# A tile of the second mixture between the two mixtures, and TensorE's operands at multiples of 256 bytes

### What is the reference?

```python
# q, k, v: (4, 8, 576, 64), causal, with a decay from cumsum(log f)
x = attention(q, k, v, f)                 # 2304 tokens x 512
def mixture(x, logits, w1, w2):           # 8 experts, 512 -> 1024 -> 512
    e = argmax(logits, axis=1)
    gate = softmax(logits)[arange(N), e]
    for i in range(8):
        m = e == i
        out[m] = gate[m, None] * (maximum(x[m] @ w1[i], 0) @ w2[i])
    return out
x = mixture(x, normed(x) @ normed(expert_emb).T / tau, w1a, w2a)
return mixture(x, x @ w_gate, w1b, w2b)
```

### What was edited?

The first 128 places of the second mixture's expert 0 are kept for tokens that the first mixture's experts 0 to 3 handled. When the routing of expert 3's last tile is entered, `reserve` raises that expert's running count to 128 if it is smaller; the places skipped stay empty. That column of the table is read while the first mixture still runs (`ent_first`), and its rows are gathered as the tile after the first mixture's last one. This "crossing tile" has the routing of the last tile's result woven into its matmuls. Results of the first mixture go back into `x1`, in place of the rows that they came from, and `y1` is gone. The crossing tile's result has buffers of its own. Tables have room for 19 tiles an expert rather than 18, expert 0 has at least 2 tiles in both mixtures, and warm-up matmuls are placed differently. Besides, tensors that TensorE reads begin at multiples of 256 bytes (some at 64) where all began at multiples of 32.

```diff
-            return ctx.enter_context(nc.sbuf_tensor(name, shape, dt))
+            return ctx.enter_context(nc.sbuf_tensor(name, shape, dt, align_bytes=align))
...
-        whi0 = sb("whi0", [P, CH, CW], F32R)
+        whi0 = sb("whi0", [P, CH, CW], F32R, align=LINE)
...
-        kA = [asb(f"kA{a}", [2 * D, SP_], F32R) for a in range(3)]
+        kA = [asb(f"kA{a}", [2 * D, SP_], F32R, align=LINE) for a in range(3)]
...
-        hT_hi = sb("hT_hi", [P, FF], F32R)
+        hT_hi = sb("hT_hi", [P, FF], F32R, align=LINE)
...
+            def reserve(ep):
+                used = rt_rk[0:1, 0:1]
+                link(dve.tensor_tensor(room[:], used, floors[0:1, bass.ds(ep, 1)], ALU.max))
+                link(dve.tensor_tensor(room[:], room[:], used, ALU.subtract))
+                link(dve.tensor_tensor(scum[1][0:1, 0:1], scum[1][0:1, 0:1], room[:], ALU.add))
...
+            def crossing_tile():
+                n = tile.get()
+                weights_ready(E + 1)
+                pe.wait_ge(x_hi, n)
+                pe.wait_ge(x_lo, n)
+                for wi, (x, w) in enumerate(((xT_hi, whi), (xT_hi, wlo), (xT_lo, whi))):
+                    for c in range(DC):
+                        if (wi, c) == (1, 2):
+                            pe.wait_ge(y_ready, tile.get(1, 1))
+                            turn_rows(y_s, yT_ps).then_inc(r_turned, 1)
+                        mm = pe.matmul(h_ps[0], x[:, c * P:(c + 1) * P], w1_sl(w[0], c, 0, 512),
+                                       start=(wi == 0 and c == 0), stop=(wi == 2 and c == DC - 1))
...
+                pe.wait_ge(rT_ready, tile.get(1, 1))
+                pe.wait_ge(ent_done[1], tile.get(1, 1))
+                logits(wg_s, rt_lg).then_inc(logits_done, 1)
...
+                        if (wi, c) == (2, 1):
+                            pe.wait_ge(oh_done, tile.get(1, B))
+                            ranks1().then_inc(rank_done, 1)
...
+                        if hf == 1 and wi == 0:
+                            pe.wait_ge(ent_done[1], tile.get(1, 2))
+                            counts(1)
+                        mm = second_layer(0, hf, wi)
...
+            crossing_tile()
+            pe.wait_ge(tiles_done, 2)
+            warm_up(WARM_UP + WARM_UP // 4)
+            pe.wait_ge(xg_in, tile.get(16))
+            turn_rows(xg, x_ps).then_inc(x_turned, 1)
+            warm_up(WARM_UP // 4)
+            rest_loop(pe, 1, functools.partial(tile_body, b=0, m=1))
...
+                for c in range(1, CH):
+                    if c == 4:
+                        act.wait_ge(ent_out, tile.get(16, 32))
+                        load_table(act, 1, 0, 0, cross_tab_in)
+                    split_hi(1, c, E + 2)
...
+            def crossing_tile():
+                n = tile.get()
+                take_entry()
+                route_choose(n, one_rt)
+                route_enter(tile.get(1, B), tile.get(16, 16), one_rk, one_ent)
+                low_half(0, n)
+                low_half(1, n)
+                count_tiles(1)
+                for c in range(0, 2):
+                    split_lo(1, c, E + 2)
+                keep_y(1, n)
...
+            rows_of(1, ent_first[:], tile.get())
+            for late in range(2):
+                store_y(0, tile.get(1, late))
+                store_entries(tile.get(1, late))
+            pool.wait_ge(tab_in[0], 16 * E // 2)
+            store_entries(tile.get(1, 2))
...
-                dst = (y1, out)[m]
+                dst = (x1, out)[m]
```

More of the change, by code:

```diff
@@ L26, in attention_moe_moe @@
     TOK = B * S
[L27 removed]
+    NRT = TOK // P + 1
     QT = (S + P - 1) // P
@@ L37, in attention_moe_moe @@
     EXPERTS = 2 * E
-    SPP = TOK // P
+    SPP = TOK // P + 1
+    CAP = P * SPP
     WARM_UP = 56
@@ L51, in attention_moe_moe, with sb @@
     x1 = nc.dram_tensor("x1", (TOK + 1, DM), F32, kind="Internal").ap()
-    y1 = nc.dram_tensor("y1", (TOK + 1, DM), F32, kind="Internal").ap()
-    tab = [nc.dram_tensor(f"table{m}", (E * TOK, 4), I32, kind="Internal").ap() for m in range(2)]
+    tab = [nc.dram_tensor(f"table{m}", (E * CAP, 4), I32, kind="Internal").ap() for m in range(2)]
     with ExitStack() as ctx:
-        def sb(name, shape, dt=F32):
-            return ctx.enter_context(nc.sbuf_tensor(name, shape, dt))
+        def sb(name, shape, dt=F32, align=32):
+            return ctx.enter_context(nc.sbuf_tensor(name, shape, dt, align_bytes=align))
         def sem(name):
@@ L145, in attention_moe_moe @@
         PT_AT = [sum(S - t * P for t in range(kt)) for kt in range(QT)]
-        probT = asb("probT", [P, PT_AT[-1] + LR])
-        maskf = asb("maskf", [P, S])
+        probT = asb("probT", [P, PT_AT[-1] + LR], align=LINE)
+        maskf = asb("maskf", [P, S], align=LINE)
+        v_s = [asb(f"v_s{a}", [P, QT, D + 1], align=LINE // 4) for a in range(3)]
         smin = asb("smin", [P, QT], F32R)
-        o_t = asb("o_t", [D + 1, SP_])
+        o_t = asb("o_t", [D + 1, SP_], align=LINE // 4)
         o_rows = [asb(f"o_rows{a}", [P, QT, DM]) for a in range(2)]
-        i_emb = asb("i_emb", [D + 1, H, BW])
+        i_emb = asb("i_emb", [D + 1, H, BW], align=LINE // 4)
         sq_j = asb("sq_j", [P, QT, D])
@@ L271, in tile_loop, with rest_loop @@
                     body(j, False)
+        def rest_loop(eng, m, body):
+            n = eng.value_load(tiles_i[m][0:1, 0:1], min_val=2, max_val=NRT)
+            with eng.Fori(1, n) as j:
+                body(j, False)
         def w1_sl(w, c, lo, n):
@@ L588, in _ @@
             tile = Counter(pe, "pe_tile", 1)
[L589 to L593, removed]
-                turn_rows(xg, x_ps).then_inc(x_turned, 1)
[L595 to L645, removed]
@@ new lines, in first_layer, with second_layer @@
+            def first_layer(b, hf):
+                for wi, (x, w) in enumerate(((xT_hi, whi), (xT_hi, wlo), (xT_lo, whi))):
+                    for c in range(DC):
+                        mm = pe.matmul(h_ps[hf], x[:, c * P:(c + 1) * P], w1_sl(w[b], c, hf * 512, 512),
+                                       start=(wi == 0 and c == 0), stop=(wi == 2 and c == DC - 1))
+                mm.then_inc(h_done[hf], 1)
+            def second_layer(b, hf, wi):
+                h, w = ((hT_hi, whi), (hT_hi, wlo), (hT_lo, whi))[wi]
+                for kk in range(4 * hf, 4 * hf + 4):
+                    mm = pe.matmul(y_ps, h[:, kk * P:(kk + 1) * P], w2_sl(w[b], kk),
+                                   start=(hf == 0 and wi == 0 and kk == 0), stop=(hf == 1 and wi == 2 and kk == FC - 1))
+                return mm
@@ new lines, in weights_ready, with tile_body @@
+            def weights_ready(ne):
+                for c in range(CH):
+                    pe.wait_ge(w_lo[c], ne)
+            def tile_body(j, split, b, m):
+                n = tile.get()
+                pe.wait_ge(x_hi, n)
+                pe.wait_ge(x_lo, n)
+                for hf in range(NHALF):
+                    first_layer(b, hf)
+                pe.wait_ge(h_relu[0], n)
+                turn_rows(h_s[:, 0:512], hT_ps[0]).then_inc(h_turned[0], 1)
+                pe.wait_ge(xg_in, tile.get(16, 16))
+                turn_rows(xg, x_ps).then_inc(x_turned, 1)
+                pe.wait_ge(y_ready, tile.get(1, 1))
@@ L656, in _ @@
-                    counts(1)
+                pe.wait_ge(h_relu[1], n)
+                turn_rows(h_s[:, 512:1024], hT_ps[1]).then_inc(h_turned[1], 1)
+                for hf in range(2):
+                    pe.wait_ge(h_hi[hf], n)
+                    for wi in range(3):
+                        if wi == 2 and m == 0 and hf == 0:
+                            pe.wait_ge(rT_ready, tile.get(1, 1))
+                            pe.wait_ge(ent_done[1], tile.get(1, 1))
+                            logits(wg_s, rt_lg).then_inc(logits_done, 1)
+                        if wi == 2 and m == 0 and hf == 1:
+                            pe.wait_ge(oh_done, tile.get(1, B))
+                            ranks1().then_inc(rank_done, 1)
+                        if wi == 2:
+                            pe.wait_ge(h_lo[hf], n)
+                        mm = second_layer(b, hf, wi)
@@ new lines, in tile_body @@
+                mm.then_inc(y_done, 1)
+                tile.add()
+            def crossing_tile():
+                n = tile.get()
+                weights_ready(E + 1)
+                pe.wait_ge(x_hi, n)
+                pe.wait_ge(x_lo, n)
+                for wi, (x, w) in enumerate(((xT_hi, whi), (xT_hi, wlo), (xT_lo, whi))):
+                    for c in range(DC):
+                        if (wi, c) == (1, 2):
+                            pe.wait_ge(y_ready, tile.get(1, 1))
+                            turn_rows(y_s, yT_ps).then_inc(r_turned, 1)
+                        mm = pe.matmul(h_ps[0], x[:, c * P:(c + 1) * P], w1_sl(w[0], c, 0, 512),
+                                       start=(wi == 0 and c == 0), stop=(wi == 2 and c == DC - 1))
+                mm.then_inc(h_done[0], 1)
```

(237 more changed lines are left out.)

225 lines of the change are left out of this document (43 added, 182 removed).

### What does the profiler show before the change?

How to read it: one execution, slowest core, us unless ns; L and a number is a source line. 1 busy time by engine, 2 the same in 40 slices (tenths; PEclk the granted TensorE clock), 3 DMA queues, 4 the chain that set the end, 5 groups by cost and what they waited for, 6 DMA issues and landing times.

```text
span 905.3 us, 16398 instructions
## 1 busy us (share of the span) xinstructions
PE 866.2 (96%) x5049; PEld 712.1 (79%) x5050; DVE 574.8 (63%) x1722; ACT 404.8 (45%) x709; POOL 293.6 (32%) x459
## 2 busy tenths in 40 slices
PE   7999999999997999999999999969999999999995
PEld 6788777677777788888888888758888888888884
DVE  7777888888865675748488757426652264426643
ACT  3555655555551552526256535205551254324541
POOL 7444445545444423223223233131122121222120
PEclk9999999999997999999999999979999999999998
DMA  4443443554513754435265534216652162516100
GB/s 143 118 119 112 127 117 114 166 150 119 148 58 101 289 175 143 156 106 186 67 222 177 173 129 160 85 33 215 218 189 93 36 225 68 191 40 220 48 24 24
DMA packets 59244, 119.63 MB, mean 132 GB/s; under 512 B 11934, under 2 KB 20638, under 8 KB 59204
## 3 DMA queue, kind: packets, MB, share of 16 engines
q1 hardware_dynamic: 49620, 96.93, 33.4%
q0 software_dynamic: 9440, 22.18, 7.7%
q10 hardware_dynamic: 144, 0.04, 0.0%
HBM read 104.13 MB, written 17.99 MB: 135 GB/s over the span
## 4 chain that ended last, share of the span: by engine, by line
PE 81%; DVE 10%; issue 3%; DMA 2%; POOL 1%; SPq 1%; ACT 0%; POOLq 0%; DVEq 0%; ACTq 0%
PE ps L639 27%; PE ps L610 26%; PE ps L445 8%; PE ps L432 5%; PE ps L440 4%; DVE ps L871 3%; PE ps L450 2%; PE ps L403 2%; PE ps L481 2%; PE ps L404 1%; PE ps L415 1%; PE ps L416 1%; DVE kA L844 1%; DVE hot L1032 1%; DVE kA L832 1%
## 5 line engine op out<-in xcount | busy, mean ns | idle before, releaser
L1092 DVE TENSOR_TENSOR wlo<-stage,whi 128x1024 fp32r<-128x1024 f32 x136 | 160.0, 1221 | 34.2 <-ACT whi L706 32.7
L706 ACT CAST whi<-stage 128x1024 fp32r<-128x1024 f32 x136 | 133.6, 1054 | 0.0
L773 ACT ACTIVATE h_s<-ps 128x512 f32<-128x512 f32 x44 | 26.4, 599 | 222.4 <-PE ps L610 222.4
L432 PE MATMUL ps<-probT,v_s 128*65 128x448 f32 (+4 forms) x384 | 103.3, 391 | 4.9 <-POOL probT L1302 4.9
L639 PE MATMUL ps<-whi,hT_hi 128*128 128x512 f32 x352 | 99.7, 405 | 0.0
L610 PE MATMUL ps<-whi,xT_hi 128*128 128x512 f32 x352 | 96.3, 396 | 3.0 <-DVE xT_lo L1198 3.0
L639 PE MATMUL ps<-whi,hT_lo 128*128 128x512 f32 x352 | 99.0, 403 | 0.0
L610 PE MATMUL ps<-whi,xT_lo 128*128 128x512 f32 x352 | 96.0, 395 | 0.0
L610 PE MATMUL ps<-wlo,xT_hi 128*128 128x512 f32 x352 | 95.6, 394 | 0.0
L639 PE MATMUL ps<-wlo,hT_hi 128*128 128x512 f32 x352 | 94.8, 391 | 0.0
L871 DVE CUSTOM_DVE_ANT_0 ps<-ps,maskf 128x576 f32<-128x576 f32 (+4 forms) x160 | 75.1, 510 | 17.4 <-PE ps L404 16.1
(11 more groups left out here) (224 smaller groups left out, 1628.7 us busy)
## 6 DMA issues: line engine op xcount, KB each, us to landing
stage<-in_moe_w SPq DMA_DIRECT2D x128, 512.0 KB, 4.4
q_raw<-in_q SPq DMA_DIRECT2D x64, 144.0 KB, 3.9
k_raw<-in_k SPq DMA_DIRECT2D x64, 144.0 KB, 3.1
v_s<-in_v SPq DMA_DIRECT2D x32, 162.5 KB, 2.3
x<-o_rows SPq DMA_DIRECT2D x8, 512.0 KB
kB<-cum_hl SPq DMA_DIRECT2D x64, 2.2 KB, 1.7
table<-entry POOLq DMA_INDIRECT x44, 2.8
table<-tinit SPq DMA_DIRECT2D x2, 288.0 KB
```

The source lines that it names most:

```text
L432: mm = pe.matmul(ps[0:D + 1, OT_AT + lo:OT_AT + hi], v_s[h % 3][:, t, :], probT[:, col:col + hi - lo], start=(t == 0), stop=(t == QT - 1 o ...
L706: act.copy(whi[b][:, c, :], stage[:, c, :]).then_inc(w_hi[c], 1)
L773: act.activation(h_s[:, 0:512], h_ps[0], ACT.Relu).then_inc(h_relu[0], 1)
L1092: dve.tensor_tensor(wlo[b][:, c, :], stage[:, c, :], whi[b][:, c, :].bitcast(F32), ALU.subtract).then_inc(w_lo[c], 1)
```

### What were the times without the change?

| | before |
|---|---|
| median of 3 runs (lowest to highest) | 907.14 us (904.95 to 907.73) |
| the profiled execution, its span | 906.93 us, 905.3 us |
| TensorE matmul busy | 866.2 us (96%) |
| TensorE weight load busy | 712.1 us (79%) |
| VectorE / ScalarE / GpSimd busy | 574.8 / 404.8 / 293.6 us |
| chain that ended last | PE 81%, DVE 10%, issue 3%, DMA 2% |
| matmuls of the two layers (lines 610 and 639) | 6 groups of 352 |
| tiles (writes of `y_idx` after a tile) | 44 |

### Faster or slower?

The kernel now needs 1.1% less time.

The changed kernel takes 896.36 us (median of 4 runs, 895.31 to 897.87) against 906.64 us; the ratio is 0.9886, with a 95% interval of 0.9866 to 0.9907. That is 10.3 us less, where 45 us were forecast. The profiled execution took 895.31 us and its span is 893.7 us.

What follows compares the result with a forecast made beforehand. TensorE was taken to bound the kernel in the mixtures, busy 96% of the span. Sum: 907 - 13 (gap) - 28 (expert alignment) - 5 (attention) = 861 us; predicted 862 us, range 852 to 896.

Steps and rivals of the forecast that it cites:

- the alignment: Expert and attention matmuls: operands at multiples of 256 save 14 ns each, 28 us plus some 5 us; two chances in three.
- The tile in the gap: Between the mixtures: crossing tile fills the hole with 12.4 us of matmuls, plus 2.5 clock, minus 2 delay, about 13 us.
- The clock: TensorE, first tile after the hole between the mixtures: low clock costs about 2.5 us, saved if the crossing tile holds it up.
- The case without any effect of the alignment: Whole kernel: operand starts give nothing back, only the gap's gain remains, 894 us.
- The case that would have made the kernel slower: Alignment does nothing, padding adds a 12.45 us tile, routing delays the next gather several microseconds: about 911 us; slower 0.04.

### Why was the prediction wrong?

**The main cause of the outcome.** The kernel became 10.3 us faster (0.9886, interval 0.9866 to 0.9907), and in the profiled execution 11.6 us. About 9.9 us of the latter come from the tile that now runs in the gap between the mixtures, and 3.3 us from the alignment, which the forecast had put at 33 us; 1.6 us are lost at the two ends, 0.6 of them within what executions differ by and 1.0 behind the issue of the last store, for which the runs show no reason. With the crossing tile kept and the operands put back at their former starts the kernel took 897.99 us against 905.46 for the kernel before on the same chip, and its tiles were back at 13.83 and 12.43 us from 13.76 and 12.34.

**The tile in the gap: the direction was right, the sum 3 us too high.** The forecast was 12.4 us for the tile, 2.5 us more because TensorE's clock would not fall, and 2 us lost because the next tile would start later; 13 us in all. The tile gave its 12.4 us. The next tile started at 609.99 us in place of 607.28, near the 609 us forecast. But measured from the end of the first mixture that is 3.6 us later, and the clock fell all the same: after a pause of 3.3 us four matmuls took 1.84 us. Of the 3.6 us, 1.4 are a later issue of the gather of the next rows, as forecast; 1.7 are the gather itself and 0.5 the turning at the low clock, and these two the forecast had at nothing. What was missed is what the crossing tile sets free. VectorE forms low parts of the next expert's weights in it, the stage is free earlier, and the loads of the expert after that run at 245 GB/s just when the next rows are gathered; the gather then takes 4.2 us from the end of its issue, against 2.4 before. With those low parts formed later it took 2.4 us again, the clock stayed up, and the passage from the first mixture's last tile to full pace was 49.62 us, as long as the one before at 49.38 with one tile more in it; in the changed kernel it was 51.93.

**The clock: it fell, and holding it up did not give the 2.5 us.** The forecast counted 2.5 us for a clock that stays up. With 120 warm-up matmuls in place of 70 behind the crossing tile it did stay up, and the kernel took 897.03 us, no less. In the profiled execution the next tile started 0.9 us sooner and took 1.5 us longer: in its middle it waited 3.11 us for the rows after it, whose gather was issued late, behind a copy of 3.20 us on GpSimd (0.92 in the changed kernel), and landed late, beside loads of weights at 370 GB/s. With the low parts formed later the clock stayed up too, and the same wait was 1.97 us.

**The alignment: this is the step that failed, by 30 us.** The forecast took the 14 ns of a matmul that do not depend on its columns as the price of operands off a multiple of 256, and counted 28 us for the experts (2,112 matmuls at 14 ns would be 29.6) and 5 us for the attention, for which it had no row. Measured were 3.3 us and nothing: the attention's matmuls of 288 columns took 135 ns before and after. Two things were wrong in it. First, it said that the weights began 128 bytes off a multiple. That was worked out from the sizes of the tensors in front of them, as if the first stood at a multiple of 256; in the compiled program the first tensor stands at byte 16,512 of each partition, which is 128 past one, and the weights stood at 66,816 and on, at a multiple, before the change already. So the moving operands of the experts did not move; what moved were the stationary ones, from 192 bytes past a multiple, and the attention's, from 96. Second, the size was wrong too: with the weights put 128 bytes off, a matmul rose by 5 ns, not by 14, and the kernel took 903.65 us. Had the weights really been off, the alignment would by that have given about 2,112 x 5 ns = 11 us (an estimate), not 28. The constant part is still there with every operand of the experts' matmuls at a multiple: 227 ns for 512 columns, beside 135 ns for 288 in the attention. What fills it stays open.

The Trainium skill, "TensorE: Matmul & The Clock Gate", section "Back-to-back issue gap", gives 518 cycles for 512 columns, 216 ns at 2.4 GHz, as the isolated gap of a single matmul; no stretch of these runs reaches it, the nearest being the 227 ns of the changed kernel, and the measurement decides.

**The range.** It ran from 852 to 896 us, and the kernel took 896.36, just above it. The case without any effect of the alignment had been put at 894 us with one chance in three. That the outcome lies so near to it is in part luck: the 3.3 us from the starts, which that case has at nothing, make up for the 3 us that the gap gave less than forecast. The case that would have made the kernel slower, a tile more through padding, did not occur: each of the second layer's three products has 352 matmuls, as before, which is 44 tiles.

### What carries over to other kernels?

A constant part of an instruction's time is not yet the price of the thing one means to change: look first whether that thing differs at all between the two programs, by the compiled addresses and not by a sum of sizes. A tile moved into a gap also moves what it sets free, here the loads of weights, which then met a small gather on the critical path; order those loads behind the gather, and then look what they meet there, which here was the next gather. And where TensorE is made faster in front of a wait that it does not set, look for the next thing that it will wait for before counting the gain.

### What did the runs show of the hardware?

- The start of an operand in SBUF has a small price on TensorE. Stationary operands 192 bytes past a multiple of 256, and rows turned from there, cost 3.3 us over 1,872 matmuls, 1.8 ns each; moving operands 128 bytes past one cost 5 ns each (4.0 in the first mixture, 5.9 in the second).
- In the attention the operands moved from 96 bytes past a multiple to a multiple, and its matmuls of 288 columns stayed at 135 ns. Half of them read their moving operand from column 288 on, 1,152 bytes behind its start and so 128 past a multiple in the changed kernel; they take no longer than the others.
- A copy of 128x4 words on GpSimd, 0.2 us when VectorE is idle, took 3.20 us in two of the runs (with the operands put back, and with the longer warm-up) while VectorE ran three subtractions with two inputs in SBUF (3.49 us), and ended with them; in the other three runs of the changed kernel and its variants it took 0.80 to 0.92 us beside the same kind of work. The Trainium skill, "GPSIMD Engine Reference", section "Specifications", has GpSimd's interfaces to SBUF shared with VectorE, with contention where VectorE's instruction has two inputs in SBUF; the trace agrees with it by the 3.20 us, though not each time.
- A gather of 128 rows landed 2.4 us after the end of its issue where the DMA engines were busy for 21 to 24% (60 to 63 GB/s), 4.2 us at 80% (245 GB/s), 5.0 us at 90% (297 GB/s) and 3.9 us where they were busy all the time (370 GB/s); the shares are those of the 5 us around it.
